# One threshold operation for two softmax tiles, issued behind both row maxima

## The diff under test

The threshold of the first tile, which stood between the two row maxima, is taken out. One operation behind both maxima now makes both thresholds, on 128 x 2 elements in place of 128 x 1, and counts its semaphore up once for two tiles. Both masks of the two tiles wait for that one operation.

```diff
-            def threshold(p, t):
+            def thresholds(p, t):
                 if p >= PAIRS:
                     return
                 n = TILES * p + t
-                dve.wait_ge(s_max, n + 1)
-                dve.tensor_scalar(thr[:, n % 2:n % 2 + 1], nmax[:, n % 2:n % 2 + 1], -1.0, tau_sb[:],
-                                  ALU.mult, ALU.subtract).then_inc(s_thr, 1)
+                dve.wait_ge(s_max, n + 2)
+                dve.tensor_scalar(thr[:], nmax[:], -1.0, tau_sb[:], ALU.mult, ALU.subtract).then_inc(s_thr, 1)
...
                 dve.wait_ge(s_exp, n + 1)
-                dve.wait_ge(s_thr, n + 1)
+                dve.wait_ge(s_thr, n // 2 + 1)
...
                 row_max(*a)
-                threshold(*a)
                 if of is not None and late:
                     inverse(of, late)
                 row_max(*b)
-                threshold(*b)
+                thresholds(*a)
                 if of is not None and not late:
                     inverse(of, late)
                 mask(*a)
                 mask(*b)
```

## What the kernel has to compute

```python
# q, k, v: (4, 8, 576, 64) float32, tau = 0.02
scores = scale * np.matmul(q, k.transpose(0, 1, 3, 2))
thresh = np.max(scores, axis=-1, keepdims=True) - tau
scores = np.where(scores >= thresh, scores, -1000000000.0)
scores = scores - np.max(scores, axis=-1, keepdims=True)
attn = np.exp(scores)
attn = attn / (np.sum(attn, axis=-1, keepdims=True) + 1e-09)
attn_out = np.matmul(attn, v)
# then x (2304 x 512): h = x @ w_in; g = h * tanh(softplus(h)); y = g @ w_out
# then (y @ w_a) * (y @ w_b) @ w_out
```

## The kernel as it stood

| what | before |
|---|---|
| time, median of 3 runs | 1225.48 us (1223.79 to 1226.29) |
| time of the profiled execution | 1225.6 us |
| its span in the trace | 1223.6 us |
| TensorE (matmul) busy | 1144.9 us, 94% |
| VectorE busy | 717.4 us, 59% |
| ScalarE busy | 556.5 us, 45% |
| mean granted TensorE clock | 0.994 |
| thresholds on VectorE, first to last start | 11.4 to 311.8 us, 144 of them, median 214 ns |

### One profiled run, no edit

How to read it: one execution, slowest core, us unless ns; L and a number is a source line. 1 busy time by engine, 2 the same in 40 slices (tenths; PEclk the granted TensorE clock), 3 DMA queues, 4 the chain that set the end, 5 groups by cost and what they waited for, 6 DMA issues and landing times.

```text
span 1223.6 us, 18558 instructions
## 1 busy us (share of the span) xinstructions
PE 1144.9 (94%) x6648; PEld 1033.6 (84%) x6648; DVE 717.4 (59%) x1447; ACT 556.5 (45%) x1083; POOL 336.6 (28%) x370
## 2 busy tenths in 40 slices
PE   4799999999878899999999998999999999999998
PEld 3566666666667799999999998999999999999997
DVE  5788887888479987878878799232121121221211
ACT  3677777777645554445454455432112121121211
POOL 4778888887346300000000023640000000000000
PEclk9999999999989999999999999999999999999999
DMA  5323424320223200000000012320000000000000
GB/s 137 78 63 87 98 53 99 83 67 23 89 69 88 77 1 1 0 0 0 0 0 0 0 38 59 112 70 27 1 1 26 0 26 0 0 26 0 26 1 26
DMA packets 32043, 47.44 MB, mean 39 GB/s; under 512 B 5872, under 2 KB 15088, under 8 KB 31984
## 3 DMA queue, kind: packets, MB, share of 16 engines
q1 hardware_dynamic: 31504, 46.09, 14.8%
q10 hardware_dynamic: 480, 0.59, 0.2%
HBM read 41.94 MB, written 4.72 MB: 38 GB/s over the span
## 4 chain that ended last, share of the span: by engine, by line
PE 73%; DVE 15%; issue 6%; ACT 4%; DMA 1%; POOL 1%; SPq 1%; DVEq 0%; ACTq 0%; POOLq 0%
PE AB L331 4%; PE OB L399 4%; PE BB L333 4%; PE OB L398 4%; PE AB L333 4%; PE AB L332 4%; PE BB L332 4%; PE BB L331 4%; PE OB L397 4%; PE HB L332 4%; PE YB L331 4%; PE HB L331 4%; PE HB L333 4%; PE YB L333 4%; PE YB L332 4%
## 5 line engine op out<-in xcount | busy, mean ns | idle before, releaser
L906 POOL TENSOR_TENSOR W<-stage,W 128x512 fp32r<-128x512 f32 x63 | 92.5, 1485 | 405.8 <-ACT W L465 405.8
L849 DVE TENSOR_TENSOR bc<-AB,bc 128x384 f32<-128x384 f32 x72 | 40.1, 558 | 264.6 <-ACT bc L663 264.6
L663 ACT ACTIVATE bc<-BB 128x384 f32<-128x384 f32 x72 | 35.3, 490 | 262.7 <-PE BB L333 259.8
L331 PE MATMUL HB<-x_hi,W 128*128 128x384 f32 x384 | 131.9, 343 | 16.5 <-POOL W L906 16.5
L331 PE MATMUL YB<-g_hi,W 128*128 128x384 f32 x384 | 130.1, 339 | 6.1 <-DVE g_lo L775 6.0
L477 ACT ACTIVATE e_sb<-S,nmax 128x576 f32<-128x576 f32 x144 | 106.9, 742 | 57.0 <-DVE nmax L697 56.9
L697 DVE TENSOR_REDUCE nmax<-S 128x1 f32<-128x576 f32 x144 | 108.7, 755 | 39.1 <-PE S L229 23.6
L332 PE MATMUL HB<-x_lo,W 128*128 128x384 f32 x384 | 130.4, 340 | 0.0
L333 PE MATMUL HB<-x_hi,W 128*128 128x384 f32 x384 | 130.1, 339 | 0.0
L333 PE MATMUL YB<-g_hi,W 128*128 128x384 f32 x384 | 129.9, 338 | 0.0
L332 PE MATMUL YB<-g_lo,W 128*128 128x384 f32 x384 | 129.6, 337 | 0.0
(11 more groups left out here) (86 smaller groups left out, 2686.4 us busy)
## 6 DMA issues: line engine op xcount, KB each, us to landing
stage<-w SPq DMA_DIRECT2D x68, 256.0 KB, 2.7
qk_raw<-qkT SPq DMA_DIRECT2D x32, 288.0 KB, 4.3
v_sb<-v SPq DMA_DIRECT2D x16, 320.0 KB, 3.2
out<-xT SPq DMA_DIRECT2D x18, 256.0 KB, 2.6
qk_raw<-qkT SPq DMA_DIRECT2D x30, 144.0 KB, 3.8
qk_raw<-qkT SPq DMA_DIRECT2D x30, 128.0 KB, 4.2
qk_raw<-qkT SPq DMA_DIRECT2D x30, 16.0 KB, 3.9
qk_raw<-qkT ACTq DMA_DIRECT2D x2, 144.0 KB, 5.8
```

The source lines that it names most:

```text
L331: pe.matmul(o, w_hi, m_hi, start=first, stop=False)
L906: pool.tensor_tensor(w_slot(q, 1), stage[stage_of[q]][:], w_slot(q, 0).bitcast(f32), ALU.subtract).then_inc(s_wlo, 1)
```

## Forecast, written ahead of the run

TensorE and VectorE were taken to limit each other in turn in attention: 4.1 to 7.2 us gained less 3.2 us lost, likeliest 2.5 us saved on 1225.5 us, giving 1223.0 us, 8 times in 10 between 1218.5 and 1227.5 us.

## Measured

Slower: a run takes 2.0% more time than it did.

The changed kernel takes 1249.62 us (1248.34 to 1250.22) against 1224.73 us (medians of four runs each; the 1225.48 us above is that of three): the ratio is 1.0201, 95% interval 1.0183 to 1.0218. It is 24.9 us slower, and the span of its profiled execution is 1248.3 us, against 1223.6 us. The last threshold starts at 336.4 us instead of 311.8 us, so nearly all of the loss arises in the attention stage.

The account below looks back on a forecast made before the run.

Parts of the forecast that it names:

- the price of the joint operation: VectorE, attention stage: the first mask needs the joint threshold's result, 0.21 us plus about 0.04 us after the second maximum.
- strongest way to the other side: Ready pairs' gains die in score waits, later masks delay matmuls: 72 pairs lose 0.05 us, 3.6 us slower, 1229.1 us.
- The gain of 4.1 to 7.2 us: Attention stage: without the threshold between, second maxima of 45 ready pairs start earlier, netting 0.09 to 0.16 us each.
- guess of 27 second maxima that wait: Half of VectorE's 55 waits for scores taken as second maxima's: some 27 of 72 pairs lose, 45 gain.
- The later first mask: First mask starts about 0.12 us later behind its second maximum; the 27 waiting pairs lose 3.2 us in all.

## Afterwards

### Why the prediction was wrong

**What made the kernel slower.** The joint threshold is a scalar operation two elements wide in SBUF, and in that form it is held on VectorE until the operation that GpSimd has in work ends. The narrow form, one element wide, was never held: its 144 instances lasted 212 to 217 ns, although GpSimd was busy for 65.5 of the 80 us from 100 us on and 53 of them started within its operations on q and k. The wide one lasts 0.228 us when GpSimd is idle and up to 1.322 us when it isn't. Its 72 instances took 35.1 us, 18.7 us over 72 x 0.228 us. The first mask waits for it, and the score matmul that needs the mask's buffer waits behind that, so the hold runs into TensorE: from 30 to 320 us the weight loads of the score matmuls waited 38.7 us for masks, against 23.4 us before. The kernel went from 1224.73 to 1249.62 us.

Four runs bear this out as the main cause. With the joint threshold computed by a reduction, at the same place, with the same waits and the same two results, no threshold lasted over 0.159 us, and the kernel took 1228.75 us, 0.30% over the kernel before instead of 2.01%. With the old order kept and all 144 thresholds only made two wide, it took 1247.87 us, 1.89% over. With both narrow thresholds behind both maxima it took 1225.47 us, 0.11% over. And with GpSimd's operations cut to 16 columns the same wide thresholds took 19.9 us in all instead of 35.1 us.

The Trainium skill (SBUF — State Buffer, section "Who interferes with whom") says that VectorE and GpSimd share a pair of SBUF ports, that a VectorE operation in a mode with two ports contends for it, and that the later one blocks fully until the first is done. The trace agrees: 30 of the 31 thresholds over 0.28 us started within one of GpSimd's operations on q and k and ended 0.01 to 0.03 us behind it. The Trainium skill (Vector Engine (DVE) Microarchitecture Reference, section "5.1 Performance modes — why throughput varies by op and dtype") says that two elements with one source in SBUF are enough for such a mode. The runs agree in what they show: one element was never held, and two elements were, with a longest operation of 1478 ns. The mode itself is in no row.

**The step that failed: the price of the joint operation.** The prediction priced the joint operation at the narrow one's 0.21 us, with nothing for a wait on another engine. It measured 0.488 us on average, because 31 of the 72 were held by GpSimd. The prediction's strongest way to the other side, 0.05 us lost in each of 72 pairs, also took that length as fixed and so stopped at 1229.1 us.

**The gain of 4.1 to 7.2 us did not exist.** The prediction took the 0.97 us between the starts of the two maxima as the first maximum plus the threshold between them, and counted on 0.21 us or more in 45 pairs. With that threshold left out, the first mask comparing with zero and nothing else moved, the kernel took 1224.93 us, ratio 1.0001 (0.9992 to 1.0011), and in a pair near 251 us the second maximum still started 0.97 us after the first, now with a wait of 0.22 us for its scores. The threshold had lain in a wait. The prediction's guess of 27 second maxima that wait was near the 24 that show it in the kernel before; but with the threshold left out it is 56 of 72, so only 16 pairs were ready and not 45. Before the change the other waits weren't listed, since the engine was busy with the threshold when the scores came. TensorE's timeline of the kernel before shows this in the very pair that the prediction read, by the last matmul of the second tile's scores:

```profile
282.11 0.29 PE L229 MATMUL S<-k_lo,q_t 128*128 128x288 f32 x1
```

It ends at 282.40 us, and the second maximum started at 282.44 us.

**The later first mask was a cost, and a small one.** The prediction said 0.12 us for a first mask that needs a threshold behind both maxima, taken off the gain of each ready pair and 3.2 us in all for the 27 others. From the start of the second maximum to the first mask it was 0.92 us before; 0.98 us with two narrow thresholds behind both maxima, at 0.11% more time; 1.05 us with the reduction, at 0.30%, or 3.7 us. In the changed kernel it is 1.13 us where GpSimd doesn't hold the threshold, 0.21 us more than before. So the delay with the reduction, 0.13 us, was about the size said, while for the wide operation the delay was mis-sized even when free: 0.23 us instead of 0.21 us for the operation, and 0.10 to 0.11 us from its end to the mask instead of 0.04 us.

**The account.** The thresholds exceed their shortest length by 18.7 us in all, and 24 of the 31 long ones, with some 16 us of that, are links in the chain of work that ended last. If all 18.7 us counts, 6.2 us of the 24.9 us are left, which the later first mask explains in size, since a delay of 0.13 us cost 3.7 us and this one is 0.21 us. With GpSimd's operations cut to 16 columns 3.5 us of excess remained, and the one run took 8.65 us more than one run of the kernel before, which fits. The division between the two is an estimate: no run had the wide operation free of holds with GpSimd's schedule unchanged. Nor does a hold always cost its length: with all 144 thresholds wide in the old order the excess was 37.3 us and the loss 23.2 us.

### What to carry to other kernels

Joining two small operations into one changes their form, and the form can decide whether the operation has to wait for another engine; look at least, median and most of a group's durations, not only at its mean, before and after. A single-element operation may be free of a conflict that the same operation on two elements has, so where VectorE and GpSimd work side by side, a joint small operation is worth trying as a reduction. And an operation between two others gains nothing when removed if the second one's input arrives only as it ends: compare the producer's end with the consumer's start before counting the gap as a gain.

### What the runs showed of the hardware

That 128x2 elements, 8 bytes in each partition, are enough for a VectorE operation to be held, and to last up to 1.48 us, was not expected. A recorded start just ahead of GpSimd's does not spare it: in the run with all 144 thresholds wide, seven started 0.01 to 0.04 us before GpSimd's next operation on k, lasted 1.44 to 1.48 us, and ended 0.01 to 0.02 us behind that operation. The kernel before already had a spread of this kind in another stage, the feed-forward layers: one VectorE operation of fixed shape, on SBUF alone, had a median of 552 ns and a most of 1640 ns over its 96 instances. That line of the kernel before, by its instructions:

```profile
L817 DVE TENSOR_TENSOR m_g<-m_hn,m_e x96: 543/552/1640, 347.3 to 764.1; 128x384 f32<-128x384 f32 x96
```

The one at 347.34 us lasted 1.61 us beside weight operations of GpSimd that ran from 345.60 to 348.54 us; the one at 600.98 us, with GpSimd idle, lasted 0.55 us. No run tested that this is the same hold. Such a spread was there to be read before the change; that it would reach an operation of two elements was not.

That VectorE starts an independent operation before the one in front of it has ended was of use in reading the rows: with both narrow thresholds behind both maxima, the first threshold started at 255.86 us, 0.09 us before the maximum in front of it ended at 255.95 us.
